# The two ends of a bias stage: one transfer each for w1 and b1, an early activation, and other PSUM banks for the last two sets

**Trace summary.** One profiled execution on the slowest core, in us unless ns is written; L12 is line 12 of the kernel. 1 busy time (PEld: TensorE's weight loads), 2 busy tenths in 40 slices (PEclk: granted clock), 3 DMA queues, 4 the chain that ended last, 5 costly groups with the idle time before them and its releaser, 6 DMA issues. The chain is left out here.

```text
span 1097.0 us, 19584 instructions
## 1 busy us (share of the span) xinstructions
PE 1058.8 (97%) x6802; PEld 836.9 (76%) x6802; DVE 678.8 (62%) x1528; ACT 626.1 (57%) x1315; POOL 90.6 (8%) x134
## 2 busy tenths in 40 slices
PE   6889999999999899999999999999999999999994
PEld 2356666666666699999999999999987888888883
DVE  7967777677779697666756656758753352632320
ACT  6967777676768576656555556657631442622320
POOL 0000000000000000000100100101022331332211
PEclk9989999999999999999999999999998999999997
DMA  7762252343422440000000000201115351621110
GB/s 215 273 222 55 56 173 51 89 134 88 118 69 79 134 158 1 29 30 30 10 21 29 29 1 29 78 29 39 54 39 189 123 198 38 212 92 40 42 38 25
DMA packets 103348, 92.18 MB, mean 84 GB/s; under 512 B 63434, under 2 KB 75082, under 8 KB 103242
## 3 DMA queue, kind: packets, MB, share of 16 engines
q1 hardware_dynamic: 98010, 79.33, 23.1%
q0 software_dynamic: 4192, 11.07, 3.2%
q10 hardware_dynamic: 1056, 0.61, 0.2%
HBM read 66.19 MB, written 25.73 MB: 84 GB/s over the span
## 5 line engine op out<-in xcount | busy, mean ns | idle before, releaser
L1013 PE MATMUL score<-dl_xt,dl_weights 128*128 128x384 f32 x1152 | 220.6, 339 | 0.0
L1013 PEld LDWEIGHTS score<-dl_xt,dl_weights 128*128 128x128 f32 x1152 | 201.9, 188 | 5.0
L591 ACT ACTIVATE at_prob<-at_neg,at_negmax 128x576 f32<-128x576 f32 (+1 forms) x160 | 124.6, 779 | 52.6 <-DVE at_negmax L672 43.5
L1177 ACT ACTIVATE dl_val<-score 128x384 f32<-128x384 f32 x96 | 47.1, 491 | 145.6 <-PE score L1013 144.9
L1267 DVE SCALAR_TENSOR_TENSOR dl_sq<-dl_sq,dl_val 128x384 f32<-128x384 f32 x96 | 53.5, 557 | 111.4 <-ACT dl_sq L1179 111.2
L672 DVE CUSTOM_DVE_ANT_0 at_neg<-score,at_bias 128x576 f32<-128x576 f32 (+1 forms) x160 | 113.9, 748 | 6.4 <-PE score L421 6.0
L1792 PE MATMUL o_acc<-dl_weights,ex_ht_hi 128*128 128x512 f32 (+1 forms) x336 | 109.9, 408 | 4.2 <-issue 4.2
L1761 PE MATMUL score<-dl_weights,ex_xt_hi 128*128 128x512 f32 x336 | 107.3, 401 | 1.4 <-DVE ex_xt_lo L1883 1.4
L436 PE MATMUL o_acc<-at_prob_t,at_v_nat 128*64 128x512 f32 (+1 forms) x320 | 85.7, 616 | 0.6 <-DVE at_o_sb L700 0.6
L1476 POOL DMA_INDIRECT slot_dram<-slot_rows,slot_i x18 | 18.1, 1006 | 765.6 <-DVE slot_i L1348 761.1
L429 PEld LDWEIGHTS pt_b<-id_sb,at_prob 128*128 128x128 f32 (+1 forms) x320 | 32.4, 141 | 62.5 <-issue 48.7
(11 more groups left out here) (218 smaller groups left out, 2167.6 us busy)
## 6 DMA issues: line engine op xcount, KB each, us to landing
dl_raw<-in_moe_w SPq DMA_DIRECT2D x12, 1024.0 KB, 6.1
ex_raw_b<-in_moe_w SPq DMA_DIRECT2D x8, 1024.0 KB, 5.6
at_bias<-bias_dram SPq DMA_DIRECT2D x3, 2304.0 KB, 8.7
bias_dram<-at_prob SPq DMA_DIRECT2D x20, 288.0 KB, 3.0
at_v_nat<-in_v SPq DMA_DIRECT2D x16, 288.0 KB, 3.1
bias_dram<-at_rows_sb SPq DMA_DIRECT2D x16, 288.0 KB, 4.5
dl_x_nat<-x_dram SPq DMA_DIRECT2D x18, 256.0 KB, 3.3
x_dram<-dl_x_sb SPq DMA_DIRECT2D x6, 768.0 KB, 3.5
```

Of the source, the lines that this page charges most:

```text
L591: nc.scalar.activation(prob[n % 2][0:m, c, :], neg[c][n % 2][0:m, :], ACT.Exp, bias=negmax[c][n % 2][0:m, 0:1], scale=-1.0, accum_out=tota ...
L1013: last = nc.tensor.matmul(h_ps[m % NHB][:, 0:CN], w[f // KT][:, k, fc], x[c % 2][:, k, :], start=k == 0 and n == 0, stop=k == KT - 1 and n ...
L1177: nc.scalar.activation(val[m % 2][:, :], h, ACT.Square).then_inc(act_step, 1)
```

**Old kernel.**

| what | value |
|---|---|
| time, median of 3 runs | 1099.4 us (1099.4 to 1099.6) |
| the profiled execution, its own time | 1098.72 us |
| its span | 1097.0 us |
| TensorE matmuls (PE) busy | 1058.8 us, 97% |
| TensorE weight loads (PEld) busy | 836.9 us, 76% |
| VectorE (DVE) busy | 678.8 us, 62% |
| ScalarE (ACT) busy | 626.1 us, 57% |
| mean granted TensorE clock | 0.987 |

**Reference program.**

```python
scores = scale * np.matmul(q, k.transpose(0, 1, 3, 2))        # 4 batches, 8 heads, 576 x 576
rel = (pos[:, None] - pos[None, :]).astype(np.float32)
psi_rel = np.log1p(np.abs(rel))
psi_i = np.log1p(np.maximum(pos[:, None].astype(np.float32), 1.0))
x = (psi_rel / psi_i)[..., None]
h = np.maximum(x @ w1 + b1, 0.0)                              # 32 hidden units
bias = h @ w2                                                 # one bias per head
scores = scores + bias.transpose(2, 0, 1)[None, :, :, :]
...                                                           # softmax, times v, then the two layers
```

**Change tried.** w1 and b1 arrive in DRAM repeated four times as columns of 128 values, so that each is loaded into its 128 partitions by one transfer in place of four. ScalarE runs one small activation ahead of its first wait for data (the first activation of a program is preceded by a load of the activation table). Sets 34 and 35 go into other banks: set 34 into `pt_a` and `pt_b`, set 35 into `o_acc` and `misc`; ScalarE reads each of them in two activations, one per bank. The first scores are issued between set 34 and set 35 and wait for the reads of sets 0 to 33 alone.

```diff
+        def acc(s):
+
+            if s < SETS - 2:
+                return [score[s % 2][:, half, 0:HALF] for half in range(2)]
+            return [bank[:, 0:HALF] for bank in ((pt_a, pt_b) if s == SETS - 2 else (o_acc, misc))]
...
         def sync(sp, dense):
-            for r in range(GQ):
-                sp.dma_start(b1c[r * HID:(r + 1) * HID, :], b1.rearrange("(j a) -> j a", a=1)).then_inc(b1_in, 16)
+            sp.dma_start(b1c[:, :], b1).then_inc(b1_in, 16)
...
                 if by_scalar(s):
                     pe.wait_ge(feat_a, by_scalar_upto(s))
-                if s >= 2:
+                if 2 <= s < SETS - 2:
                     pe.wait_ge(acc_read, s - 1)
+                if s == SETS - 1:
+                    pe.wait_ge(shift_read, 2)
+                    pe.wait_ge(lo_done, NP)
                 for half in range(2):
                     for c in range(4):
-                        last = nc.tensor.matmul(score[s % 2][c * 32:(c + 1) * 32, half, 0:HALF], w2_blk[:, :],
+                        last = nc.tensor.matmul(acc(s)[half][c * 32:(c + 1) * 32, :], w2_blk[:, :],
                                                 feat[s % NF][:, c, half * HALF:(half + 1) * HALF], start=True, stop=True)
...
                 if n == 0:
-                    pe.wait_ge(acc_read, SETS)
+                    pe.wait_ge(acc_read, SETS - 2)
...
             for s in range(SETS):
                 bias_set(s)
+                if s == SETS - 2:
+                    scores(0, 0)
...
-                if real((n + 1) // QT):
+                if real(g) and real((n + 1) // QT):
                     scores((n + 1) // QT, (n + 1) % QT)
...
-            for r in range(GQ):
-                act.dma_start(w1c[r * HID:(r + 1) * HID, :], w1.rearrange("a j -> j a")).then_inc(w1_in, 16)
+            act.dma_start(w1c[:, :], w1).then_inc(w1_in, 16)
...
-                nc.scalar.activation(rows_sb[s % NR].rearrange("p (a c) -> p a c", a=2), score[s % 2][:, :, 0:HALF],
-                                     ACT.Identity, bias=shift[0 if by_scalar(s) else 1][:, 0:1],
-                                     scale=rows_scale[:, s:s + 1]).then_inc(acc_read, 1)
+                to = rows_sb[s % NR].rearrange("p (a c) -> p a c", a=2)
+                by = dict(bias=shift[0 if by_scalar(s) else 1][:, 0:1], scale=rows_scale[:, s:s + 1])
+                if s < SETS - 2:
+                    last = nc.scalar.activation(to, score[s % 2][:, :, 0:HALF], ACT.Identity, **by)
+                else:
+                    for half in range(2):
+                        last = nc.scalar.activation(to[:, half, :], acc(s)[half], ACT.Identity, **by)
+                last.then_inc(acc_read, 1)
...
+            act.wait_ge(shift_zeroed, 1)
+            nc.scalar.activation(shift[0][:, :], shift[0][:, :], ACT.Relu).then_inc(table_in, 1)
             act.wait_ge(dist_scaled, 1)
             act.wait_ge(bounds_set, 2)
             feature(0)
             feature(1)
             act.wait_ge(shift_done, 1)
-            act.wait_ge(shift_zeroed, 1)
+            act.wait_ge(table_in, 1)
...
+    laid_out = {**inputs, "w1": np.tile(inputs["w1"].reshape(-1, 1), (GQ, 1)), "b1": np.tile(inputs["b1"].reshape(-1, 1), (GQ, 1))}
```

More of the change, by code:

```diff
@@ L213, in bias_and_attention @@
         shift_done, shift_zeroed, shift_read = sem("shift_done"), sem("shift_zeroed"), sem("shift_read")
+        table_in = sem("table_in")
         feat_v, feat_a = sem("feat_v"), sem("feat_a")
@@ L492, in tensor @@
             pe.wait_ge(w2_rep_in, 16)
-            pe.wait_ge(b1_in, 16 * GQ)
+            pe.wait_ge(b1_in, 16)
             nc.tensor.matmul(o_acc[:, 0:1], w2_rep[:, :, :].rearrange("j a h -> j (a h)"), b1c[0:HID, :],
@@ L713, in vector @@
             last.then_inc(padded, 1)
-            dve.wait_ge(b1_in, 16 * GQ)
+            dve.wait_ge(b1_in, 16)
             nc.vector.tensor_scalar(neg_b1[:, :], b1c[:, :], -1.0, None, ALU.mult).then_inc(b1_negated, 1)
@@ L719, in vector @@
             nc.vector.tensor_scalar(lower[:, :], psi_sb[:, :], neg_b1[:, 0:1], None, ALU.mult).then_inc(bounds_set, 1)
-            dve.wait_ge(w1_in, 16 * GQ)
+            dve.wait_ge(w1_in, 16)
             dve.wait_ge(dist_in, 16)
@@ L2040 @@
     arrays, io = {}, {}
-    for name, a in {**{n: np.ascontiguousarray(x) for n, x in inputs.items()}, **shape_constants()}.items():
+    laid_out = {**inputs, "w1": np.tile(inputs["w1"].reshape(-1, 1), (GQ, 1)), "b1": np.tile(inputs["b1"].reshape(-1, 1), (GQ, 1))}
+    for name, a in {**{n: np.ascontiguousarray(x) for n, x in laid_out.items()}, **shape_constants()}.items():
         arrays[f"in_{name}"] = a
```

**Forecast.** It took VectorE's features to bound the start, then a chain over TensorE, VectorE and ScalarE, and soon TensorE. Start 1.3, end 2.8 and clock 1.0 summed to 5.1 us: 1094.3 us, range 1092.6 to 1096.8.

**Effect.** Change in run time: -0.31%.

The changed kernel took 1094.94 us, the median of 8 runs (1093.37 to 1096.67), against 1098.36 us (1097.14 to 1099.60) for the kernel before in its 8 runs: a ratio of 0.9969, with a 95% interval of 0.9958 to 0.9980. That is 3.4 us, or 0.3%, faster, and the interval stays clear of 1. The profiled execution took 1094.96 us with a span of 1093.2 us, 3.8 us less than before. Over its later runs the kernel before had medians of 1098.1 to 1098.6, so the 1099.4 of its first three runs was on the high side.

The account below looks back on a forecast made before the run.

Parts of the forecast that it names:

- The start: First features on VectorE: three b1 issues go, psi lands up to 1.4 us earlier, features start as much earlier; 1.3 us.
- The early activation: Start of ScalarE: the table load leaves its way, but VectorE sets the pace; counted as nothing.
- The end: End of bias stage: first scores follow set 34, first exponential moves 1.5 us, second scores about 2.5; estimated 2.8 us.
- The clock at the first scores: Between 60 and 75 us: gaps closed, most of some 7 us at the lower clock should stay high; 1.0 us.
- It should come through: After the first scores: the 5.1 us gain lies ahead of a stage bound by TensorE, so it should reach the total.
- its way to a slower kernel: Busy stage: low clock moves there, two 7 us stretches cost half their length each, 7 us, about 1101.3; slower 0.03.
- The base: Whole kernel: the time before the change, 1099.4 us, from which the 5.1 us gain was taken.

**Why the prediction was right, and which of its terms were off.**

The kernel got faster by 3.4 us (1094.94 against 1098.36, ratio 0.9969 with an interval of 0.9958 to 0.9980). The main cause is the new end of the bias stage: the first scores no longer wait for ScalarE's last reads, and the last exponential comes 2.5 us earlier for it. The earlier start adds 0.8 us, and the low clock that TensorE had behind the gaps around the first scores is gone, which is worth 2.2 us in the profiled execution of the kernel before and about 1.0 us in two others with the same chain. The forecast was 1094.3 us in a range of 1092.6 to 1096.8: right in direction and in size. Its sum was 1.3 for the start, 2.8 for the end and 1.0 for the clock, 5.1 us.

- **The start, forecast 1.3 us, measured 0.8.** The forecast took away the issue time of three transfers, 1.4 us, and let psi land nearly that much earlier. With the loads alone changed the first feature came at 7.11 us in place of 7.91. The step that failed is that a transfer lands a fixed time after its issue: psi took 3.9 us from issue to landing before and 4.5 behind the change, and these 0.6 us are what is missing. b1's 128 packets of 4 bytes went out only as fast as the distances' packets beside them, until 4.24 us, and psi's stood behind them. With b1, w1 and psi in one transfer the first feature came at 6.35 us in one profile, at 6.74 and 6.55 in two others. That VectorE never pauses between there and the last set, so that the start is passed on in full, held in the changed kernel: the first exponential moved by 0.8 us too. It does not hold in every execution: in that of the changed kernel with idle matmuls at the start of the dense layer VectorE waited 0.47 us for TensorE at 14 us, and the first exponential came 0.5 us later.
- **The early activation, forecast nothing, measured nothing.** Alone it gave a ratio of 1.0003 (0.9991 to 1.0015). The table load of 1.28 us left the start of ScalarE, which does not set the pace. The Trainium skill, "ScalarE activation tables: per-element evaluation and per-set limits" (What a function is on this engine), gives 1283 ns for such a load, and the trace's 1.28 us agrees.
- **The end, forecast 2.8 us, measured about 2.5.** Two kernels without a low clock near 64 us compare it: with the new end alone the last exponential starts at 351.8 us, with the old end and filled gaps at 354.3. The steps held one by one: the first scores followed set 34 (at 58.45, 59.4 less the start's 0.8 and a little), the first exponential then waited for ScalarE's last read and moved by 1.6 us beyond the start, where 1.5 was forecast, and the second scores by 2.8, where 2.5 was forecast. Putting the scores behind set 35 again, with the banks kept, lost 1.4 us; letting the exponential pass the read gained only 0.2. The times bear it out: with idle matmuls around the first scores and at the start of the dense layer, and no low clock at either place, the kernel with the old chain took 1094.11 us and the changed kernel with those at the dense layer alone, which had none either, 1091.08, 3.0 us less (2.1 by the ratios to the kernel before), where start and end add up to 3.3.
- **The clock at the first scores, forecast 1.0 us, measured 2.2 in one execution and about 1.0 in two.** In the profiled execution of the kernel before TensorE was busy for 2.11 us of the 4 from 60 to 64, then ran 6.8 us at half speed (0.77 over 15 us) while it was busy nearly all the time (5.74 of 6 us). With idle matmuls in the gaps and the chain unchanged, the clock stayed at 1.00, the first exponential stayed at 64.0, and the last one came 2.2 us earlier. The forecast had seen 7 us at the lower level, and for low clocks in a busy stage it reckoned with half their length; here it took 1.0 us without a row for it. Half of 6.8 would have been 3.4, so the measured 2.2 lies between: part of the stretch was waiting, the larger part was work in the way. For the execution that it was read from, the term was too small by more than half. But with only the loads or only the activation changed, so with the same chain, the low clock lasted 3.4 us and cost 0.9 to 1.0: that the term of 1.0 fits these is luck, as nothing in the forecast led to a shorter stretch.
- **"It should come through", which for the pair of profiles it did not in full.** The forecast took the stage that follows to be bound by TensorE and so to hand the gain on. The attention did: from the first exponential to the last one it is 289.3 us with the new end alone and 289.4 in the changed kernel, which started 0.8 us earlier. But at the start of the dense layer TensorE waits 2.46 us for VectorE, and behind this gap the clock fell in the profiled execution of the changed kernel (0.66 over the 5 us from 370, which at half speed is 5 x 0.34 / 0.5 = 3.4 us) and not in that of the kernel before: 1.5 us of the 5.4 went there. With the gap filled by idle matmuls the clock stayed up and the kernel took 1091.08 us. The forecast had low clocks moving into a later stage as its way to a slower kernel, but the change does not bring this one: seven of nine kernels with this gap show it, among them those with only the loads or only the activation changed. Against the latter, whose chain is the old one and whose clock fell at both places, the changed kernel is 4.3 us ahead at the last exponential (355.4 to 351.1) and 4.4 at the last of the dense layer (799.1 to 794.7). There nothing is given back.
- **The base.** The forecast counted from 1099.4 us, the median of three runs; in its eight runs beside the changed kernel the kernel before had 1098.36. The forecast gain of 5.1 us was 1.7 too large and the base 1.0 too high, so that the time was missed by only 0.6, which is partly luck. The fair comparison is that of the gains, 5.1 forecast and 3.4 measured.

What is not explained is why the medians gain only 3.4 us. The terms that the traces give add up to 0.8 + 2.5 + 1.0 = 4.3 us with the short low clock at the first scores and to 5.5 with the long one. Part of the answer may lie behind the dense layer, where the change touches nothing and the profiles still differ by more than that: from there to the end it took 298.4 us in the kernel before and 298.5 in the changed one, but 295.8 to 299.9 over all thirteen profiles. In the five whose low clock between 1070 and 1085 us lasted 3.4 us it took 295.8 to 297.1, in the eight where it lasted 6.8 us 297.7 to 299.9. Which lengths the executions without a profile had is not on record, so the cause stays open.

What the clock costs from run to run is seen in the kernel before itself: of 63 further executions the seven with a mean granted clock of 0.991 had a median of 1095.6 us, the nine with 0.985 one of 1100.4. Nearly 5 us of spread go with the granted clock, more than the change is worth. The Trainium skill, "TensorE: Matmul & The Clock Gate" (Part 1: The HAM clock gate), says that the gate knows only a full and a half rate and that a kernel meets it at a different phase in each run; the traces agree with the first, with stretches at 0.50 and 1.00 and none between, and fit the second, with the same gap of 2.46 us followed by a low clock in one execution and by none in another, though no row shows the phase itself. What stays open too is the rest of the gain of the idle matmuls. Those around the first scores brought the kernel before 3.7 us, of which 2.2 were seen at the last exponential. Those at the start of the dense layer brought the changed kernel 3.9 us, of which 1.5 were seen behind their gap, but the kernel before only 0.3 on top of the others.

**What to carry to other kernels.**

When a short wait of TensorE stands ahead of a stretch in which TensorE is the bound, price it as the wait plus what the low clock behind it costs on work in the way, and take that from rows of the stretch itself: here the clock was worth 2.2 us in one execution and 1.0 in two others, beside 2.5 us for the chain. One profile is one draw of such a stretch; a second one of the same kernel shows how far its length moves. A wait that can't be shortened can be filled with matmuls into a bank that is free, if they end before the real work is ready: 18 of them gave 3.7 us here; 11 in another place gave 3.9 on the changed kernel, but only 0.3 more on the kernel before, which already had the 18. And a small transfer issued beside a large one went out here in step with the large one's packets, so put what is needed first into one transfer of few, wide packets instead of counting issues.

**What the runs showed of the hardware that was not expected.**

- 128 packets of 4 bytes took from 2.32 to 4.24 us beside a transfer of 574 KB, and 128 packets of 584 bytes from 2.08 to 4.42 beside the same one: 146 times the bytes cost 0.4 us more.
- TensorE's clock fell behind a single gap of 2.46 us in some executions and not in others, for 3.4 us, and behind gaps of 1.04 and 1.60 us with scores of about 1.1 us between them, for 6.8 us (in two other executions 3.4). Idle matmuls kept it at 1.00 in both profiles with the first gaps filled and in all four with the second.
- Half speed cost less than half of its length: 2.2 us for 6.8 and about 1.0 for 3.4 behind the first scores, 1.5 for 3.4 at the start of the dense layer.
- Matmuls that compute nothing made the whole program 0.3% faster (ratio 0.9967, 0.9955 to 0.9980), as much as a change of loads, banks and order.
